# A delta-rule recurrence beside an MLP: the next unit's Gram products, masks, halves and levels of A, two to three steps further up

### What is the reference?

```python
# q, k, v: (4, 8, 768, 48); beta: (4, 8, 768); all float32
k_n = k / (norm(k) + 1e-6)
for t in range(S):                                   # delta-rule recurrence
    y[:, :, t] = q_t @ state
    v_old = state^T @ k_t
    state = state + beta_t * outer(k_t, v_t - v_old)
x = y as (3072, 384)
x = silu(x @ w_in) @ w_out                           # d_ff 2048
P = exp(x @ w_gate - max); 8 x (normalise rows, columns)
for e in range(8):                                   # 384 -> 1024 -> 384
    out += P[:, e:e+1] * (relu(x @ w1[e]) @ w2[e])
```

### What does the change do?

For the next unit x, on each engine's list: the Gram products move from steps 3 and 6 to 2 and 4 (TensorE); the four masks from steps 4, 5, 7, 8 to 3, 4, 5, 6 (VectorE); the high halves of A and P from 9 and 10 to 7 and 9 (ScalarE); levels 0 and 1 from 11, both, to 8 and 9, and the start of Z from 13 to 12 (VectorE); level 2, the low half of A, the low half of P and level 3 from 10, 11, 12, 13 to 8, 9, 11, 10 (GpSimd). No operation is added, dropped or resized.

```diff
@@ TensorE
-                    if x and s in (3, 6):
-                        gram(x, s // 6)
+                    if x and s in (2, 4):
+                        gram(x, s // 4)
@@ GpSimd
-                    if x and s == 10:
+                    if x and s == 8:
                         pool.wait_ge(s_aph_a, x.n + 1)
                         off_diagonal(x, 2)
+                    if x and s == 9:
+                        low_a(x)
+                    if x and s == 10:
+                        off_diagonal(x, 3)
                     if x and s == 11:
-                        low_a(x)
-                    if x and s == 12:
                         low_p(x)
-                    if x and s == 13:
-                        off_diagonal(x, 3)
@@ ScalarE
+                    if x and s == 7:
+                        high_a(x)
                     if x and s == 9:
-                        high_a(x)
-                    if x and s == 10:
                         high_p(x)
@@ VectorE
-                    if x and s in (4, 5, 7, 8):
-                        mask(x, {4: 0, 5: 1, 7: 2, 8: 3}[s])
+                    if x and s in (3, 4, 5, 6):
+                        mask(x, s - 3)
@@ VectorE
-                    if x and s == 11:
+                    if x and s in (8, 9):
                         dve.wait_ge(s_aph_a, x.n + 1)
-                        off_diagonal(x, 0, s_off0)
-                        off_diagonal(x, 1, s_off1)
+                        off_diagonal(x, s - 8, (s_off0, s_off1)[s - 8])
@@ VectorE
-                    if x and s == 13:
+                    if x and s == 12:
                         start_z(x)
```

### What does the profiler show before the change?

The page is one execution under the profiler, slowest core; times in us unless marked ns, Lnnn a source line. Parts: engine busy times, 40 slices in busy tenths (PEclk is TensorE's granted clock), DMA queues, the critical chain, the costliest instruction groups (busy, mean ns, idle before and its releaser), DMA issues.

```text
span 2468.4 us, 47830 instructions
## 1 busy us (share of the span) xinstructions
PE 2239.2 (91%) x20070; PEld 1406.5 (57%) x20070; DVE 1126.2 (46%) x1710; ACT 715.1 (29%) x1388; POOL 645.3 (26%) x566
## 2 busy tenths in 40 slices
PE   2568888888888897999799999999999999999999
PEld 2457777776777783554355555555555555555555
DVE  7877778778777632222222222222222222222222
ACT  2455445555554541111111111111111111111111
POOL 6455666656556623444200000000000000000000
PEclk9779998999999998999899999999999999999999
DMA  3210111011100021001001001001001000000000
GB/s 82 72 20 15 21 21 21 9 21 21 21 15 15 5 104 51 0 0 52 0 0 51 0 0 51 0 0 51 0 0 51 0 0 0 0 0 0 26 24 27
DMA packets 92624, 52.32 MB, mean 21 GB/s; under 512 B 75696, under 2 KB 89008, under 8 KB 92112
## 3 DMA queue, kind: packets, MB, share of 16 engines
q1 hardware_dynamic: 89632, 44.14, 6.6%
q10 hardware_dynamic: 2864, 6.30, 0.7%
HBM read 45.72 MB, written 4.72 MB: 20 GB/s over the span
## 4 chain that ended last, share of the span: by engine, by line
PE 70%; DVE 12%; issue 10%; POOL 5%; ACT 3%; DMA 0%; POOLq 0%; DVEq 0%; SPq 0%
PE pC L684 13%; PE pP L671 13%; PE pZ L671 13%; PE pA L684 6%; PE pB L684 6%; PE pM L587 6%; PE pM L601 5%; DVE off L1110 2%; POOL sums L819 2%; PE pC L417 2%; PE pP L448 1%; DVE IP L1125 1%; DVE Z L1119 1%; PE pP L433 1%; PE pZ L452 1%
## 5 line engine op out<-in xcount | busy, mean ns | idle before, releaser
L671 PE MATMUL pP<-x,wf 128*128 x1728 | 407.6, 381 | 36.9 <-DVE h L1288 36.7
L671 PE MATMUL pZ<-x,wf 128*128 x1728 | 404.3, 379 | 0.0
L1017 ACT ACTIVATE h<-pP 128x512 f16<-128x512 f32 x192 | 114.7, 597 | 977.4 <-PE pP L671 977.4
L684 PE MATMUL pC<-wf,h 128*128 128x384 f16 x2304 | 382.2, 326 | 0.0
L684 PEld LDWEIGHTS pC<-wf,h 128*128 128x128 f16 x2304 | 225.4, 98 | 149.0
L671 PEld LDWEIGHTS pP<-x,wf 128*128 128x128 f16 x1728 | 169.7, 98 | 238.2 <-DVE h L1288 37.6
L671 PEld LDWEIGHTS pZ<-x,wf 128*128 128x128 f16 x1728 | 169.1, 98 | 204.2 <-issue 0.6
L1288 DVE SCALAR_TENSOR_TENSOR h<-pP,h 128x512 f16<-128x512 f32 x192 | 132.8, 692 | 280.6 <-ACT h L1017 280.6
L743 POOL TENSOR_TENSOR off<-aph,negmask 128x1024 f16<-128x1024 f16 x96 | 219.5, 2297 | 143.8 <-ACT aph L876 143.8
L587 PE MATMUL pM<-x,wf 128*128 128x256 f16 x1728 | 234.7, 285 | 9.3 <-DVE g L1193 6.6
L1288 DVE SCALAR_TENSOR_TENSOR h<-pZ,h 128x512 f16<-128x512 f32 x192 | 132.8, 692 | 237.6 <-ACT h L1017 237.6
(11 more groups left out here) (173 smaller groups left out, 2591.8 us busy)
## 6 DMA issues: line engine op xcount, KB each, us to landing
stage<-in_moe_w SPq DMA_DIRECT2D x16, 1536.0 KB, 10.1
k_in<-in_k SPq DMA_DIRECT2D x24, 192.0 KB, 4.1
x<-in_q SPq DMA_DIRECT2D x24, 192.0 KB, 3.9
v_in<-in_v SPq DMA_DIRECT2D x24, 192.0 KB, 2.9
out<-out_sb SPq DMA_DIRECT2D x5, 768.0 KB, 3.6
x<-in_moe_w_in ACTq DMA_DIRECT2D x1, 3072.0 KB, 11.8
x<-in_moe_w_out ACTq DMA_DIRECT2D x1, 3072.0 KB, 13.1
out<-out_sb SPq DMA_DIRECT2D x1, 576.0 KB, 3.0
```

Source lines behind the costliest of these rows:

```text
L671: ins = pe.matmul(pH[f % 2][:, :], a, m, start=kd == 0 and i == 0, stop=kd == KD - 1 and i == 2)
L684: ins = pe.matmul(dst[:, 0:DM], a, m, start=f == 0 and i == 0, stop=f == FT2 - 1 and i == 2)
L1017: nc.scalar.activation(hbuf[:, 0, f, :], pH[f % 2][:, :], ACT.Relu).then_inc(s_hh_ready, 1)
```

### What were the times without the change?

| | before |
|---|---|
| median of 3 runs | 2466.52 us (2464.8 to 2470.38) |
| profiled execution | 2470.09 us, its span 2468.4 us |
| TensorE matmul busy | 2239.2 us, 91% |
| VectorE busy | 1126.2 us, 46% |
| ScalarE busy | 715.1 us, 29% |
| GpSimd busy | 645.3 us, 26% |
| 450 to 600 us: TensorE / VectorE / GpSimd busy, of 150 us | 127.4 / 117.4 / 91.2 us |
| mean granted TensorE clock | 0.962 of full speed |

### What did the forecast say?

TensorE was taken as the busiest engine, stopped once per unit at the last merge. Net 1.45 us plus some 0.3 us from earlier Gram products, 1.75 x 20 = 35 us, less about 3 us, gave 2435 us, range 2403 to 2468.

### What happened to the run time?

Slower: a run takes 2.3% more time than it did.

The changed kernel takes 2523.01 us (2521.01 to 2523.39) against 2465.9 us before on the same chip: ratio 1.0226, 95% interval 1.0209 to 1.0244. The change costs 57 us.

What follows compares the result with a forecast made beforehand.

Steps and rivals of the forecast that it cites:

- the give-back: TensorE at L448, behind VectorE's later step 10 identity product: new stop averaging 2 us, leaving 1.45 us gained per unit.
- The lengths that the forecast names for it: Level products off 0 and off 1 on VectorE: median 2.22 us, least 0.68 us; GpSimd's copies 2.13 us.
- The merge's stop: TensorE waits at the last merge (L474) for VectorE's negated product (L1131): 58.7 us in 17 units, 3.45 us each.
- most of it: Moving off 0 and off 1 from step 11 to 8 and 9 should clear most of the 3.45 us at L474.
- The 3 us set aside for the tighter halves of q and k: Deduction from the 35 us sum for tighter q and k halves ahead of step 2: about 3 us.
- That the level products stay slow: VectorE and GpSimd level products hinder each other, so both stay slow wherever they stand together; VectorE's median 2.22 us.
- The way to the other side: VectorE falls behind in steps 8 to 10: 4 us stop every unit, 20 x 0.5 us lost, 2477 us; slower 0.13.

### Why was the prediction wrong?

The forecast was 2435 us, 31 us faster; measured were 2523 us, 57 us slower and outside the range of 2403 to 2468.

**The main cause** is an overlap of GpSimd and VectorE that the forecast left out. The change starts GpSimd's level products two steps earlier (their input, the high half of A, comes earlier), and in every second unit they then run beside VectorE's k normalisation. Two of its operations on 16 elements take 2.1 us in place of 0.17 there, the whole normalisation 7.8 us in place of 2.3. The state save stands behind it and behind one level product, and TensorE stops 6.7 us at the state read, 53.2 us in 16 units. With the normalisation one step earlier the changed kernel took 2451.33 us, 72 us less. With its order untouched, and GpSimd made to wait for the normalisation, it took 2463.52 us. In the kernel before, where that normalisation does not overlap, the same step earlier is worth nothing (2466.06 us), and three steps later, into GpSimd's run, costs 65 us (2529.83 us).

**The second cause.** The start of Z went from step 13 to 12 and so passed the gated MLP products of step 13: a 4.0 us stop of TensorE in every second unit. With Z put back alone the changed kernel took 2488.41 us, 35 us less; Z moved alone in the kernel before costs 43 us (2508.11 us). The prediction did not price this move at all, though it is one line of the diff.

**The step that failed** is the give-back. The forecast took 3.45 us of stop per unit at the last merge and gave back "a new stop at L448 of about 3 us in units with normalisation and 1 us in the others, 2 us on average", at the product that reads the identity product of step 10. There the waits only went from 0.7 to 1.0 us per unit. One product earlier in TensorE's list, at the state read, stood the new stop of 6.7 us. In units with a normalisation the two together are 8.1 us (6.7 and 1.4), against the 3 that were forecast; in the others TensorE waits 0.6 us, against 1. The mistake was the give-back's input and its place. The normalisation was priced at its old 2.3 us while the same text said that VectorE's level products are slow because GpSimd's run beside them. (The lengths that the forecast names for it do not show that alone; the timelines of the kernel before do, with GpSimd's product from 486.77 and VectorE's from 487.21.) That reading was applied to the two products that are slow already, and not to the operations that the moved run would newly meet. And the queue behind them was followed only to the identity product of step 10: the state save of step 9, and its reader in step 10, come first.

**What held.** The merge's stop was the right thing to aim at: 3.45 us per unit became 0.26 us (4.2 us in 16 units), even better than "most of it". With the normalisation one step earlier and Z back at step 13, putting levels 0 and 1 back to one step cost 69 us, and the stop came back with 4.4 us per unit. The 3 us set aside for the tighter halves of q and k were about right too: TensorE waits 2.1 us for them in 16 units. That the level products stay slow was right in the main (2.21 us median, 2.22 before; but the first of the two takes 0.69 us where it is ahead of GpSimd's run). With both repairs the kernel took 2407.02 us, ratio 0.9749 (0.9733 to 0.9766): a gain was there and was covered by two costs. That it is larger than forecast is not the forecast's doing. Against the kernel before, the MLP periods are 64.3 us shorter: 27.2 us of that is idle time, against some 32 forecast from stops, and 37.1 us is TensorE's busy time for the same products, at a granted clock of 1.00 in place of 0.93. The forecast had no term for the clock.

**The way to the other side** was named with 2477 us, as 4 us at each unit. The stops of the changed kernel sum to 117.9 us over 8 pairs of units between 200 and 800 us, 14.7 us per pair, against 85.9 us over 8.5 pairs before, 10.1 us. That is 4.6 us per pair, and over some ten pairs it accounts for the 46 us lost in the MLP periods, as does TensorE's idle time there (45.4 us more, with 0.4 us more busy time). So the way down was seen in kind, later stops behind a late VectorE, but with a loss of 2.3 us per unit in place of 0.5. A further 11 us were lost in the first three periods, which the sum left out; with the normalisation one step earlier they came back (first product of L587 at 144.5 us, 154.9 without).

### What carries over to other kernels?

When a block of GpSimd work moves in time, list every VectorE operation that it will newly run beside, down to the smallest, and price each at the wait for a whole GpSimd operation, unless a trace shows that its kind is not held (here the reciprocals and the operations that read PSUM); a chain of small dependent ones can pay once per link. Then follow VectorE's queue to the first reader on the critical engine, in list order, not to the reader whose wait is largest today. A move by one step is a move past whatever else the list holds between, and that has to be read off line by line.

### What did the runs show of the hardware?

A VectorE operation that is held is not slowed in proportion to its size: it lasts to the end of the GpSimd operation that was running when it started, plus at most its own length. The normalisation's operation on 16 elements (L1063) took 2.14 us for 0.17 and ended 0.03 us after GpSimd's. The one on 768 elements (L1067) took 2.53 us for 0.96: it started at 443.49, GpSimd's product ended at 445.20, and it ended 0.82 us later, at 446.02; GpSimd's next operation, from 445.14, then took 2.85 us, where the same line takes 2.12 in the kernel with the normalisation at step 11. With the normalisation put into GpSimd's run in the kernel before, the wait depended on the moment of the start in the same way: an operation on 16 elements that began at 442.08, 0.39 us into a GpSimd operation that ended at 443.81, took 1.76 us. The Trainium skill, page "SBUF — State Buffer", section "Who interferes with whom", says that VectorE operations with two SBUF inputs contend with GpSimd's that read SBUF, and VectorE's two-port modes with GpSimd, over one pair of ports that is an exclusive lock, held for a whole instruction. The traces agree, with L1063 ending 0.03 us after GpSimd's L743.

Not all are held. Operations with an input in PSUM kept their length beside GpSimd (L1125 0.69 us from 483.33, with GpSimd busy from 482.71 to 485.92; L1161 0.71 us for two from 448.47, inside GpSimd's operation of 447.96 to 450.53). So did the reciprocal on the same 16 elements in SBUF (L1065, 0.25 us from 443.20, inside GpSimd's product of 443.07 to 445.20).

A stop of TensorE can cost more than its own length. Windows of TensorE in the changed kernel around the 6.7 us stop (stretch, its length, PE busy, granted clock, DMA share, GB/s):

```profile
430.00:442.00 12.00, 11.90 (x248) 1.00 0.01 3
443.00:449.00 6.00, 0.00 (x0) 0.71 0.00 0
449.30:455.50 6.20, 4.77 (x56) 0.50 0.01 3
456.00:463.00 7.00, 7.00 (x88) 1.00 0.67 112
```

The clock is at its upper level (2.4 GHz) ahead of the stop, drops to the lower one (1.2 GHz) within it and is still there for six microseconds after work resumes; the same twelve products, just after the stop and a little later:

```profile
452.85 2.74 PE L601 MATMUL pM<-h,wf 128*128 128x256 f16 x12
457.44 1.48 PE L601 MATMUL pM<-h,wf 128*128 128x256 f16 x12
```

What that is worth over the MLP periods (first to last start of L587, the same products in every kernel; us):

| kernel | length | TensorE idle | TensorE busy | granted clock |
|---|---|---|---|---|
| before | 767.3 | 100.3 | 667.0 | 0.93 |
| changed | 813.1 | 145.7 | 667.4 | 0.91 |
| changed, start of Z back at step 13 | 776.3 | 126.3 | 650.0 | 0.94 |
| changed, normalisation at step 7 | 747.0 | 92.5 | 654.5 | 0.95 |
| changed, both of these | 703.0 | 73.1 | 629.9 | 1.00 |
| both, levels 0 and 1 at step 11 | 776.2 | 109.4 | 666.8 | 0.92 |

Two things stand in it. The mean clock of a stretch can fall without a cost: from before to changed it went from 0.93 to 0.91 and the busy time stayed, since the longer stops are themselves counted, and the last three microseconds of the 6.7 us stop (446.2 to 449.2) are at the lower level. And where the long stops are gone (none over 2.6 us between 200 and 800 us with both repairs), the clock gives back 37.5 of the 110.1 us that the two repairs save. It also explains why together they gave 9 us more than their sum: the idle times add up exactly (53.2 and 19.4 against 72.6 us), and the busy time falls by 7.2 us more than the two alone (12.9 and 17.4 against 37.5 us).
